# Turning softmax probabilities in 32x32 squares on VectorE in place of 128x128 turnings on TensorE

## What was changed

In the tiles behind the first, PE's turnings and ACT's copies are taken out. DVE instead turns the probabilities with sixteen instructions a batch. Each of them takes 32 partitions, eight matrices and 32 columns of each, and writes the turned squares straight to SBUF. They stand in three slots of 5, 6 and 5 instructions, two blocks apart; the first slot is at block 6 (before, PE turned at block 8), and PE multiplies with v behind block 11 as before. The second batch comes twelve blocks later. In the list of the first tile, during which the second tile's attention is made, the steps are moved too. The first tile's own attention keeps PE's turnings. A wait of PE for the shifted scores is added ahead of the block with O.

```diff
@@ -60,10 +60,12 @@
 
 
 
+
+    TURNS = ((0, 5), (5, 11), (11, 16))
     BATCHES = GROUPS // 2
-    ATTENTION_AT = [{offset: 0, offset + 12: 1} for offset in (2, 4, 8, 11)]
-
-    FIRST_ATTENTION_AT = [{8: 0, 17: 1}, {10: 0, 18: 1}, {13: 0, 22: 1}, {15: 0, 25: 1}]
+    ATTENTION_AT = [{offset: 0, offset + 12: 1} for offset in (2, 4, 6, 11)]
+
+    FIRST_ATTENTION_AT = [{7: 0, 16: 1}, {8: 0, 18: 1}, {10: 0, 20: 1}, {15: 0, 25: 1}]
 
     ctx = ExitStack()
     with ctx:
@@ -428,10 +430,10 @@
                 span = expd[:, first:first + pairs, :, :]
                 nc.scalar.activation(span, span, ACT.Exp, scale=SCALE).then_inc(exp_done, pairs // PAIRS)
 
-            def copy_probs_T(done, dst, src, pairs=2 * PAIRS):
-                act.wait_ge(probs_turned, done)
-                nc.scalar.activation(dst[:, 0:pairs, :, :].rearrange("p (b x) e s -> p b (x e s)", b=2), src,
-                                     ACT.Copy).then_inc(pT_ready, pairs // PAIRS)
+            def copy_probs_T(g):
+                act.wait_ge(probs_turned, g + 1)
+                nc.scalar.activation(probs_T[0][:, 0:PAIRS, :, :].rearrange("p (b x) e s -> p b (x e s)", b=2),
+                                     left(FIRST_DUO[g]), ACT.Copy).then_inc(pT_ready, 1)
 
             def stage_x(tile, b):
                 act.wait_ge(attn_done, batch_done(tile, b))
@@ -444,9 +446,7 @@
                     nc.scalar.activation(x_hi[:, kt, :], stage[:, kt, :], ACT.Copy).then_inc(x_hi_ready, 1)
 
             def attention(tile, t, at):
-                S_AT, _, P_AT, O_AT = at
-                if t in P_AT:
-                    copy_probs_T(batch_done(tile, P_AT[t]), probs_T[P_AT[t]], duo_banks[ATTN_DUO][:, :, :])
+                S_AT, _, _, O_AT = at
                 if t in O_AT:
                     if O_AT[t] == 0 and (not isinstance(tile, int) or tile > 1):
                         act.wait_ge(y_stored, 16 * (tile - 1))
@@ -562,10 +562,10 @@
             for g in range(GROUPS):
                 exp_scores(g + 1, g % 2 * PAIRS, PAIRS)
                 if g >= 1:
-                    copy_probs_T(g, probs_T[0], left(FIRST_DUO[g - 1]), PAIRS)
+                    copy_probs_T(g - 1)
                     round_w1(g - 1)
                     round_first_x(g - 1)
-            copy_probs_T(GROUPS, probs_T[0], left(FIRST_DUO[GROUPS - 1]), PAIRS)
+            copy_probs_T(GROUPS - 1)
             round_first_x(GROUPS - 1)
             for n in range(GROUPS - 1, SPLIT_EARLY):
                 round_w1(n)
@@ -593,7 +593,10 @@
                 nc.vector.reduce_max(rowmax[:, 0:pairs, :], scores, AX.X).then_inc(max_done, groups)
                 dve.wait_ge(max_done, done)
 
-                wait(dve, probs_turned, done - 2)
+                if pairs == PAIRS:
+                    wait(dve, probs_turned, done - 2)
+                else:
+                    dve.wait_ge(pT_ready, done - 2)
                 nc.vector.tensor_tensor(expd[:, first:first + pairs, :, :], scores,
                                         rowmax[:, 0:pairs, :].unsqueeze(3).to_broadcast([P, pairs, 2, CHUNK]),
                                         ALU.subtract).then_inc(shifted, groups)
@@ -623,8 +626,23 @@
                     nc.vector.tensor_tensor(x_lo[:, kt, :], stage[:, kt, :], x_hi[:, kt, :].bitcast(F32),
                                             ALU.subtract).then_inc(x_lo_ready, 1)
 
+            def turn_probs(tile, b, begin, end):
+
+
+                dve.wait_ge(probs_ready, batch_done(tile, b))
+                probs = expd[:, :, :, :].rearrange("p a c s -> p a (c s)")
+                turned = probs_T[b][:, :, :, :].rearrange("p a e s -> p a (e s)")
+                for n in range(begin, end):
+                    queries, keys = slice(n // 4 * 32, n // 4 * 32 + 32), slice(n % 4 * 32, n % 4 * 32 + 32)
+                    made = nc.vector.transpose(turned[keys, :, queries], probs[queries, :, keys])
+                if end == 16:
+                    made.then_inc(pT_ready, 2)
+
             def attention(tile, t, at):
-                S_AT, NORM_AT = at[0:2]
+                S_AT, NORM_AT, TURN_AT, _ = at
+                for k, (begin, end) in enumerate(TURNS):
+                    if t - 2 * k in TURN_AT:
+                        turn_probs(tile, TURN_AT[t - 2 * k], begin, end)
                 if t in S_AT:
                     shift_scores(batch_done(tile, S_AT[t]), duo_banks[ATTN_DUO][:, :, :])
                 if t in NORM_AT:
@@ -779,13 +797,13 @@
                                                     qk_in[rows, g, 0, 2 * a + e, :], qk_in[rows, g, 1, 2 * a + e, :], start=True, stop=True)
                 last.then_inc(scores_done, 1)
 
-            def turn_probs(done, dst, first=0, pairs=2 * PAIRS):
-                pe.wait_ge(probs_ready, done)
-                for a in range(pairs):
-                    cols = a % (pairs // 2) * P
-                    last = nc.tensor.transpose(dst[:, a // (pairs // 2), cols:cols + P],
-                                               expd[:, first + a, :, :].rearrange("p c s -> p (c s)"), identity[:, :])
-                last.then_inc(probs_turned, pairs // PAIRS)
+            def turn_probs(g):
+                pe.wait_ge(probs_ready, g + 1)
+                for a in range(PAIRS):
+                    cols = a % (PAIRS // 2) * P
+                    last = nc.tensor.transpose(left(FIRST_DUO[g])[:, a // (PAIRS // 2), cols:cols + P],
+                                               expd[:, g % 2 * PAIRS + a, :, :].rearrange("p c s -> p (c s)"), identity[:, :])
+                last.then_inc(probs_turned, 1)
 
             def attend(g, dst, turned):
                 for a in range(PAIRS):
@@ -819,8 +837,6 @@
                         pe.wait_ge(g_ready, 4)
                     for h in range(2):
                         score(2 * S_AT[t] + h, (left, right)[h](ATTN_DUO))
-                if t in P_AT:
-                    turn_probs(batch_done(tile, P_AT[t]), duo_banks[ATTN_DUO][:, :, :])
 
             def three(dst, pairs, start, stop):
 
@@ -888,6 +904,9 @@
                             pe.wait_ge(qk_loaded[2 * at[0][t] + h], 16 * (tile + 2))
 
                         wait(pe, x_staged, GROUPS * tile + 2 * at[0][t])
+                    if t in at[3] and not last:
+
+                        pe.wait_ge(shifted, batch_done(tile + 1, at[3][t]))
                     if kind == "up":
                         h_block(tile, f, first)
                     elif not before:
@@ -973,7 +992,7 @@
                 if g + 1 == GROUPS:
 
                     pe.wait_ge(x_lo_ready, 2)
-                turn_probs(g + 1, left(FIRST_DUO[g]), g % 2 * PAIRS, PAIRS)
+                turn_probs(g)
                 if g == 0:
                     keep_busy(6, bank[5])
                 elif g == 1:
```

## The computation

```python
scores = scale * np.matmul(q_c, k_c.transpose(0, 1, 2, 4, 3))     # 64x64 for each chunk and head
scores = scores - np.max(scores, axis=-1, keepdims=True)
attn = np.exp(scores)
attn = attn / (np.sum(attn, axis=-1, keepdims=True) + 1e-09)
out = np.matmul(attn, v_c)
...
x = attention output as (4608, 512)
h = x @ w_in                                                      # 512 -> 2048
g = np.where(h > 0.0, h, alpha * (np.exp(np.minimum(h, 0.0)) - 1.0))
x = g @ w_out                                                     # 2048 -> 512
gate = 1.0 / (1.0 + np.exp(-(x @ w_gate)))                        # 512 -> 1536
out = (gate * (x @ w_val)) @ w_out2                               # 1536 -> 512
```

## Baseline

| what | value |
|---|---|
| time, median of 3 runs | 1693.01 us (1692.27 to 1693.51) |
| profiled execution: time, span | 1694.54 us, 1692.7 us |
| PE busy | 1683.8 us (99%) |
| DVE busy | 809.1 us (48%) |
| ACT busy | 501.4 us (30%) |
| POOL busy | 309.8 us (18%) |
| chain that ended last | PE 98%, DMA 1% |

### One profiled run, no edit

How to read it: one execution, slowest core, us unless ns; L and a number is a source line. 1 busy time by engine, 2 the same in 40 slices (tenths; PEclk the granted TensorE clock), 3 DMA queues, 4 the chain that set the end, 5 groups by cost and what they waited for, 6 DMA issues and landing times.

```text
span 1692.7 us, 26007 instructions
## 1 busy us (share of the span) xinstructions
PE 1683.8 (99%) x10302; PEld 1479.1 (87%) x10302; DVE 809.1 (48%) x1269; ACT 501.4 (30%) x869; POOL 309.8 (18%) x263
## 2 busy tenths in 40 slices
PE   8999999999999999999999999999999999999999
PEld 7888888888888888888889999999999999999998
DVE  4655455556556454544343444444435345344434
ACT  4443332323332333323331232232232223223222
POOL 4443322222213120001201021020021002102000
PEclk9999999999999999999999999999999999999999
DMA  8124333332323240001275445445446444544541
GB/s 330 63 85 165 116 133 115 102 124 87 130 84 136 81 139 25 25 0 62 88 301 214 173 178 203 175 181 199 174 161 220 171 172 174 205 173 145 196 173 38
DMA packets 42098, 241.88 MB, mean 143 GB/s; under 512 B 4032, under 2 KB 4032, under 8 KB 30656
## 3 DMA queue, kind: packets, MB, share of 16 engines
q1 hardware_dynamic: 42048, 241.19, 39.4%
HBM read 193.99 MB, written 47.19 MB: 142 GB/s over the span
## 4 chain that ended last, share of the span: by engine, by line
PE 98%; DMA 1%; DVE 0%; SPq 0%; ACT 0%; issue 0%; POOL 0%; DVEq 0%
PE banks L828 64%; PE banks L922 31%; PE banks L795 1%; PE banks L778 1%; PE banks L786 1%; PE banks L850 1%; DMA raw<-in_w 1%; SPq L228 0%; SPq L225 0%; DVE value L668 0%; POOL expd L358 0%; DVE u L662 0%; DVE a_ring L673 0%; ACT stage L541 0%; DVE z_rows L767 0%
## 5 line engine op out<-in xcount | busy, mean ns | idle before, releaser
L922 PE MATMUL banks<-x_op,ring 128*128 128x384 f32 x3024 | 540.1, 336 | 0.6 <-ACT first_product L500 0.5
L922 PEld LDWEIGHTS banks<-x_op,ring 128*128 128x128 f32 x3024 | 528.6, 188 | 8.2 <-ACT first_product L500 1.1
L828 PE MATMUL banks<-act_hi,weights 128*128 128x512 f32 x1152 | 356.8, 391 | 0.0
L828 PE MATMUL banks<-x_hi,weights 128*128 128x512 f32 x1128 | 350.5, 392 | 0.0
L828 PE MATMUL banks<-wo,a_ring 128*128 128x512 f32 x1296 | 308.0, 391 | 0.0
L828 PEld LDWEIGHTS banks<-wo,a_ring 128*128 128x128 f32 x1296 | 242.2, 188 | 48.0
L828 PEld LDWEIGHTS banks<-act_hi,weights 128*128 128x128 f32 x1152 | 214.8, 188 | 45.0
L662 DVE TENSOR_TENSOR u<-first_product,banks 128x384 f32<-128x384 f32 x144 | 79.8, 554 | 356.0 <-PE banks L922 355.1
L828 PEld LDWEIGHTS banks<-x_hi,weights 128*128 128x128 f32 x1128 | 209.4, 188 | 43.1
L828 PE MATMUL banks<-act_lo,weights 128*128 128x512 f32 x576 | 224.3, 389 | 0.0
L828 PE MATMUL banks<-x_lo,weights 128*128 128x512 f32 x564 | 219.6, 389 | 0.0
(11 more groups left out here) (66 smaller groups left out, 1032.5 us busy)
## 6 DMA issues: line engine op xcount, KB each, us to landing
ring<-gv_scratch SPq DMA_DIRECT2D x72, 1792.0 KB, 7.3
gv_scratch<-prep_parts SPq DMA_DIRECT2D x24, 896.0 KB, 4.5
qk_in<-in_qk SPq DMA_DIRECT2D x36, 512.0 KB, 5.4
v_rows<-in_v SPq DMA_DIRECT2D x36, 256.0 KB, 4.3
y_scratch<-stage SPq DMA_DIRECT2D x9, 1024.0 KB, 5.0
y_in<-y_scratch SPq DMA_DIRECT2D x6, 1536.0 KB, 6.8
raw<-in_w SPq DMA_DIRECT2D x16, 512.0 KB, 9.3
out<-z_rows SPq DMA_DIRECT2D x5, 1536.0 KB, 11.6
```

What stands on the lines that cost most here:

```text
L828: last = nc.tensor.matmul(dst, stationary, moving, start=start and j == 0, stop=stop and j == 2)
L922: last = nc.tensor.matmul(dst, w_parts[:, a, :], x_parts[:, b, :], start=BEGINS[j] and k == 0 and i == 0, stop=k == KH - 1 and i == 2, ski ...
```

## Measured

Run time went up by 5.9%.

The kernel after takes 1793.28 us (median; 1792.36 to 1794.55) against 1693.09 us before: ratio 1.0593, 95% interval 1.0575 to 1.0611. It is about 100 us slower.

What follows compares the result with a forecast made beforehand. The prediction took TensorE (PE), busy 99% of the span, to bound the kernel. Waits for DVE's squares lose about 63 us over eight tiles, less 15 us of freed turnings: 48 us slower, 1741 us, range 1710 to 1785.

Steps and rivals of the forecast that it cites:

- the sum: Whole kernel: eight tiles at 7 to 9 us lose about 63 us, less 15 us of turnings: 48 us slower, 1741 us.
- the price of a square: DVE's turning slots: about 0.36 us per square instruction, from subtractions at 0.625 us; slots hold 1.8, 2.1 and 1.8 us.
- PE bounds the kernel, and its turnings give about 15 us back: Attention of the eight tiles behind the first: about 0.9 us a batch, sixteen batches, about 15 us back.
- DVE's backlog makes the product wait: Slots between DVE's ELU chains: in-order, already late DVE ends squares about 247.7 us; PE wants to attend at 243.82 or 242.9.
- The waits: PE at attention: nearly 5 us in a tile's first batch, 2 to 4 us in the second, less in the first tile's schedule.
- The other side: If a square costs 0.15 us or less, or the chain overlaps the turning, PE never waits: 1678 us; faster 0.1.
- the other end: DVE's squares at twice the predicted price cost over 100 us more.

## Review

### Why the prediction was wrong: right mechanism, one term too small and one left out

The prediction gave 1741 us (1710 to 1785) and slower; 1793.28 us was measured, against 1693.09. **The main cause of the loss is that the sixteen squares put 7.18 us of work a batch on a VectorE (DVE) that is already late in that stretch, so that TensorE (PE) stands still ahead of the product with v, 82.0 us in sixteen waits, and behind each of them runs for a while at half its clock, which costs another 30 us.** PE's freed turnings, 14 us, are small beside it. With the product two blocks later, and the squares unchanged, the waits at the product fell to 7.8 us and the kernel took 1696.35 us; with one copy in place of the sixteen squares it took 1682.82 us.

The step that failed is the sum: it counted a wait as the time in which nothing runs and put the slow restart behind it at nothing. That restart is the largest term that was missed, about 31 us. Turnings and waits as measured, without it, make 1693.1 - 14.0 + 82.0 + 1.4 (one more short wait) = 1762.5 us, inside the range. The second step, smaller, is the price of a square.

- *PE bounds the kernel, and its turnings give about 15 us back.* Right: 0.87 or 0.88 us a batch in the chain that ended last, sixteen times, is 14.0 us. A wait in the first tile for the weights that GpSimd (POOL) splits takes part of that back, which I did not foresee: with a copy in place of the squares it was 2.6 us, plus 1.6 us of slow matmuls, and the net gain 10.4 us.
- *DVE's backlog makes the product wait.* Right, and shown from two sides. Moving the product two blocks back took the waits away. Putting all squares right behind the normalisation left 81.8 us of waits, only at an up block instead, and 1799.31 us.
- *A square costs 0.36 us.* Too low: a square lasts 0.436 us and the next starts about 0.45 us after it. I took the pace of four subtractions in a row (0.625 us each, though each lasts 0.69) and reduced it by the price of the missing elements; the squares do not overlap in that way. In the stretch that the prediction added up, from the first square to the last, it had 12.7 us, and 14.16 us was measured (259.54 to 273.70). The two chains of the ELU (the activation behind the first layer) between the slots took 3.5 us each, as forecast, so the difference is the squares.
- *The waits: nearly 5 us in the first batch of a tile, 2 to 4 in the second, less in the first tile.* The first batches waited 6.3 us in five of the eight tiles (4.5 to 6.9 in the others) and the second ones 4.9 to 5.3 us in four and 3.1 to 4.1 in four. The first tile's schedule did not wait less: it had the longest wait, 6.87 us, and 4.12 us. The total is 82.0 us against about 63. The price of a square, 1.4 to 1.5 us a batch or some 23 us in all, is enough for the difference. That is an estimate; the one run that lowered the price, the copy of 1.24 us, had no wait at the product left.
- *What the sum left out: the clock.* After a wait of 6.28 us the granted clock was 0.50 (1.2 GHz); the product took 1.99 instead of 1.09 us of the chain and the next 36 matmuls 9.50 instead of 8.39 us, 2.0 us together. Over the sixteen batches the chain has 30.3 us of this. The total gives the same: 100.2 us of loss + 14.0 - 82.0 - 1.4 leaves about 31 us. That PE's clock is the reason, and not the wait as such, is shown by 40 dummy turnings on PE ahead of the wait: the wait ended no earlier, the mean granted clock rose from 0.973 to 0.995, and the kernel was 20.1 us faster. About 8 us of slow matmuls were left in that run.
- *The other side (a square at 0.15 us or less, 1678 us).* It did not come: 0.436 us each. The copy, the nearest to it, took 1682.82 us. For the other end, squares at twice the price, the prediction says over 100 us more; its own prices make that about 92 us on top of the 1741 (sixteen times 5.7 to 5.8 us).

That the time came out slower was not luck, since the wait is where the prediction put it.

A page bears on the square's price. The Trainium skill, "VectorE: DVE Perf Modes", section "The TRN2 errata", gives the time of an fp32 tensor_tensor add of N elements as (N+151)/0.96 ns and says that the fixed part is paid once in each instruction. Used for a square, which the page does not claim, that is an estimate of 424 ns for 256 elements; the trace has 425 to 442 ns, median 436, so it agrees within 3%. By that estimate sixteen squares would have been 6.8 us.

### What to carry to other kernels

An engine that is 48% busy over the whole program can have no room where you put the work: read its timeline in that stretch, and look whether its next instruction begins with idle time or right behind the last. Price many short instructions by the duration of one, not by the pace of overlapping long ones, and try the latest place that the consumer allows. When a change makes PE wait for several us, add the slow restart to the sum: here 1.9 us a batch on average on top of waits of 3.1 to 6.9 us.

### What the runs showed of the hardware

The slow stretch came at another place behind a short wait than behind a long one, but it did not get cheaper. After 4.5 us and more the product took 1.98 or 1.99 us; after 4.12 us it took 1.60 us; after 3.07 or 3.08 us 1.16 to 1.25 us, near the undisturbed 1.16. These are lines of PE's timeline in the kernel after:

```profile
110.35 1.60 PE L813 MATMUL banks<-probs_T,v_rows 64*64 64x64 f32 x64 [4.12 <-issue]
168.95 1.98 PE L813 MATMUL banks<-probs_T,v_rows 64*64 64x64 f32 x64 [5.37 <-issue]
208.86 1.21 PE L813 MATMUL banks<-probs_T,v_rows 64*64 64x64 f32 x64 [3.08 <-issue]
```

But behind each of the sixteen waits the windows view has a stretch with a granted clock of 0.50 (1.2 GHz); behind the short ones it lies later, in the matmuls. Behind the wait of 3.08 us it runs from 210 to 212 us, and the 132 matmuls took 31.65 us. The first line is of the windows view, the next three of the chain of the kernel after, and the last of the chain of the kernel before, where 132 matmuls take 30.15 us:

```profile
210.00:212.00 2.00, 2.00 (x8) 1.61 (x6) 0.69 (x1) 1.20 (x3) 0.00 (x0) 0.50 0.43 119
...
205.78 3.08 issue
208.86 1.21 PE banks L813 x64
210.07 31.65 PE banks L844 x132
...
187.05 30.15 PE banks L828 x132
```

Product and matmuls together lost about 1.6 us behind that wait, 1.4 us behind one of 4.97 us, 2.0 us behind one of 6.28 us and 2.6 us behind one of 5.20 us: in these runs the cost does not follow the length of the wait, and what sets it is open.

The square's cost, too, was new: 256 elements in each of 32 lanes take 0.436 us, while a subtraction of 512 elements on all 128 lanes takes 0.69 us. PE's eight turnings of a batch cost 0.87 us, DVE's sixteen squares for the same data 7.18 us.
